# Low half of x formed in PSUM by TensorE instead of by a subtraction on VectorE, in the first stage of an attention and two-MLP kernel

### What does this kernel compute?

```python
for t in range(S):                       # B, H, S, D = 4, 8, 768, 48
    state = f[:, :, t, :, None] * state + einsum('bhd,bhe->bhde', k[:, :, t], v[:, :, t])
    y[:, :, t] = einsum('bhd,bhde->bhe', q[:, :, t], state)       # f = sigmoid(f_logit)
x = y as (B, S, H * D)                   # 4 x 768 x 384
u = x + (x.T @ U @ V).T                  # rank 32, over the sequence
x = u + relu(u @ w_ch1) @ w_ch2          # 384 -> 1536 -> 384
h = gelu(x @ w_in); u, v = halves of h   # 2 x 512
x + (u * (w_sg @ (layer_norm(v) * g_ln) + b_sg)) @ w_out
```

### Which lines change?

For five of the six chunks of the first stage the low half no longer comes from VectorE. TensorE turns x once right behind the turning of k, and ScalarE copies out the high half; after the scores TensorE turns x a second time into the same bank and adds the product of a matrix with -1 on its diagonal (made once, from the identity) with the high half. ScalarE copies the sum out as the low half. The first turning moves from behind the scores to ahead of the filling products and the scores, and on ScalarE the copy of the high half moves ahead of `seed`. The sixth chunk and the later phases stay as they were.

```diff
-def split_hi(nc, out, src, func=ACT.Copy):
-    return nc.scalar.activation(out, src, func)
+def split_hi(nc, out, src, func=ACT.Copy, scale=1.0):
+    return nc.scalar.activation(out, src, func, scale=scale)
...
+            def lo_of_x(n):                                   # ScalarE
+                act.wait_ge(x_less, n + 1)
+                split_hi(nc, xs[1][:, n % NC, :], y_bank(n)[:, 0:C]).then_inc(x_lo, 1)
+
+            def minus_one():
+                act.wait_ge(const_ready, 3)
+                split_hi(nc, minus[:, :], ident[:, :], ACT.Copy, -1.0).then_inc(minus_ready, 1)
...
                 gate(1)
+                minus_one()
                 for n in range(NC - 1):
                     if n:
                         keep_xT(n - 1)
                     rows_of_kd(n)
+                    if n:
+                        hi_of_x(n - 1)
                     seed(n + 1)
                     exp(n + 2)
                     if n:
-                        hi_of_x(n - 1)
+                        lo_of_x(n - 1)
                     gate(n + 2)
...
                 hi_of_x(NC - 2)
+                lo_of_x(NC - 2)
                 keep_xT(NC - 1)
...
                     decay_q(n + 1)                            # VectorE
-                    if n:
-                        lo_of_x(n - 1)
                     update_state(n)
...
                 grow_k(NC)
-                lo_of_x(NC - 2)
                 lo_of_piece(0)
...
+            def less_x(n):                                    # TensorE
+                pe.wait_ge(minus_ready, 1)
+                pe.wait_ge(x_hi, n + 1)
+                for i in range(CT):
+                    nc.tensor.matmul(y_bank(n)[:, i * P:(i + 1) * P], xT[:, i, n % NC * P:(n % NC + 1) * P],
+                                     ident[:, :], start=i == 0, stop=False, is_transpose=True)
+                nc.tensor.matmul(y_bank(n)[:, 0:C], minus[:, :], xs[0][:, n % NC, :], start=False, stop=True)\
+                    .then_inc(x_less, 1)
...
                 for n in range(NC):
                     if n:
+                        turn_x(n - 1)
                         fill_scores(n)
                     scores_of(n)
                     if n:
-                        turn_x(n - 1)
+                        less_x(n - 1)
                     fill_output(n)
                     output_of(n)
```

More of the change, by code:

```diff
@@ L88, in attention_and_first_mlp @@
         causal = sb("causal", [P, P])
+        minus = sb("minus", [P, P], F32R)
         ps_sc = ps("ps_sc", [P, 2, 512])
@@ L107, in attention_and_first_mlp @@
         x_hi, x_lo = sem("x_hi"), sem("x_lo")
+        minus_ready, x_less = sem("minus_ready"), sem("x_less")
         U_in, V_in = sem("U_in"), sem("V_in")
```

### What did one profiled run look like?

One profiled execution on the slowest core, in us unless ns is written; L12 is line 12 of the kernel. 1 busy time (PEld: TensorE's weight loads), 2 busy tenths in 40 slices (PEclk: granted clock), 3 DMA queues, 4 the chain that ended last, 5 costly groups with the idle time before them and its releaser, 6 DMA issues. The chain is left out here.

```text
span 705.1 us, 13107 instructions
## 1 busy us (share of the span) xinstructions
PE 692.4 (98%) x5507; PEld 662.8 (94%) x5507; DVE 408.2 (58%) x731; ACT 238.0 (34%) x436; POOL 82.6 (12%) x95
## 2 busy tenths in 40 slices
PE   8999999999999999999999999899999999999997
PEld 7988999999999999999999999799989999998996
DVE  7979946647556557656525232286563555656244
ACT  6556524315423315323204122173033205213210
POOL 1112000000000000000000212134032003203000
PEclk9999999999999999999999999999999999999999
DMA  8992122212113212110002300530030030000001
GB/s 250 292 278 60 59 66 68 75 55 90 55 56 91 65 42 90 56 40 35 1 1 79 112 34 1 185 118 1 34 101 1 1 125 11 1 34 34 0 1 68
DMA packets 28427, 48.83 MB, mean 69 GB/s; under 512 B 3040, under 2 KB 14528, under 8 KB 28368
## 3 DMA queue, kind: packets, MB, share of 16 engines
q1 hardware_dynamic: 25168, 43.27, 20.0%
q10 hardware_dynamic: 3200, 4.72, 1.9%
HBM read 38.54 MB, written 9.44 MB: 68 GB/s over the span
## 5 line engine op out<-in xcount | busy, mean ns | idle before, releaser
L47 PE MATMUL ps_m<-hid_h,w_h 128*128 128x384 f32 x288 | 98.4, 342 | 0.0
L47 PE MATMUL ps_m<-uT_h,w_h 128*128 128x384 f32 x288 | 97.9, 340 | 0.0
L49 PE MATMUL ps_m<-hid_h,w_l 128*128 128x384 f32 x288 | 96.4, 335 | 0.0
L49 PE MATMUL ps_m<-uT_h,w_l 128*128 128x384 f32 x288 | 96.4, 335 | 0.0
L48 PE MATMUL ps_m<-uT_l,w_h 128*128 128x384 f32 x288 | 96.3, 334 | 0.0
L48 PE MATMUL ps_m<-hid_l,w_h 128*128 128x384 f32 x288 | 96.2, 334 | 0.0
L518 DVE SCALAR_TENSOR_TENSOR hid_l<-ps_m,hid_h 128x384 fp32r<-128x384 f32 x96 | 52.7, 554 | 58.0 <-ACT hid_h L41 58.0
L41 ACT ACTIVATE hid_h<-ps_m 128x384 fp32r<-128x384 f32 x96 | 46.7, 491 | 100.5 <-PE ps_m L49 100.4
L47 PE MATMUL psum<-w_sgT_h,vn_h 128*128 128x384 f32 x192 | 64.1, 334 | 0.0
L48 PE MATMUL psum<-w_sgT_l,vn_h 128*128 128x384 f32 x192 | 64.1, 334 | 0.0
L49 PE MATMUL psum<-w_sgT_h,vn_l 128*128 128x384 f32 x192 | 64.1, 334 | 0.0
(11 more groups left out here) (155 smaller groups left out, 1431.3 us busy)
## 6 DMA issues: line engine op xcount, KB each, us to landing
fkq<-fkq_dram SPq DMA_DIRECT2D x71, 224.0 KB, 3.0
v<-v_rows_dram SPq DMA_DIRECT2D x24, 256.0 KB, 3.9
w_raw<-moe_w_ch_dram SPq DMA_DIRECT2D x8, 576.0 KB, 6.6
x_dram<-stage ACTq DMA_DIRECT2D x8, 576.0 KB, 3.0
out_dram<-o_sb SPq DMA_DIRECT2D x24, 192.0 KB, 1.9
x_a<-x_dram SPq DMA_DIRECT2D x2, 1152.0 KB, 6.5
w_sgT_raw<-moe_w_sgT_dram SPq DMA_DIRECT2D x6, 384.0 KB, 6.2
x_b<-x_dram SPq DMA_DIRECT2D x2, 1152.0 KB, 7.5
```

The costliest lines, as they stand in the source:

```text
L47: nc.tensor.matmul(out, lh, rh, start=start, stop=False)
L49: return nc.tensor.matmul(out, ll, rh, start=False, stop=stop)
```

### What were the times without the change?

| | |
|---|---|
| time, median of 3 (lowest, highest) | 706.09 us (705.59, 707.99) |
| profiled execution: its time, its span | 706.82 us, 705.1 us |
| TensorE (PE) busy | 692.4 us, 98% |
| VectorE (DVE) busy | 408.2 us, 58% |
| ScalarE (ACT) busy | 238.0 us, 34% |
| GpSimd (POOL) busy | 82.6 us, 12% |
| granted TensorE clock | 0.996 |

### What was expected?

TensorE was taken to bound the first stage; 0.56 us of new work and about 0.25 us of waiting, together 0.8 us a round, 4.1 us in five, gave 706.1 + 4.1 = 710.2 us, range 708.5 to 711.7.

### Faster or slower?

About level: a run takes 0.5% more time than it did.

The changed kernel took 709.86 us (median of 6 runs, 708.98 to 711.52); the kernel before, run beside it, 707.56 us (median of 6, 705.59 to 707.99). The ratio is 1.005 with a 95% interval of 1.0037 to 1.0063, which is 2.6 to 4.5 us slower (3.5 us at 1.005). The span of the profiled execution is 707.4 us, its time 709.11 us.

The account below looks back on a forecast made before the run.

Parts of the forecast that it names:

- TensorE as the bound, and VectorE as the one that waits: First stage: TensorE sets the pace, VectorE idles 0.16 us a round for it; five subtractions of 0.55 us less buy nothing.
- The price of the second turning and the product: First stage, each of five rounds: the second turning and the product with minus identity hold TensorE 0.56 us.
- The wait for the copy of xT: First stage, first turning directly behind the turning of k: with the handover about 0.25 us of waiting per round.
- Nothing behind the stage absorbs the delay: The mixing after the first stage is TensorE's too and starts from its last output, so all 4.1 us stay.
- The strongest way to the other side: First stage: VectorE's chain sets the round, up to 0.55 us less each, 2.7 us in all; faster by over 0.3%: 0.05.

### Why was the prediction right?

**The main cause.** The kernel became slower because TensorE, which sets the pace of the first stage, got 0.56 us more work and 0.22 us of waiting in each of five rounds, one round for each chunk of 128 tokens. The round grew from 6.97 to 7.74 us, and the first stage from 39.57 to 43.41 us, 3.84 us. The time grew by 3.5 us (2.6 to 4.5). With the work of the filling products, which nobody reads, cut in the changed kernel, and nothing else altered, the round fell by what was cut: to 7.30 us with three of six made tiny (0.44 us cut), to 7.06 us with three left out (0.67 us cut). So it is occupancy of TensorE that costs, and not a chain of data through the new copies.

**TensorE as the bound, and VectorE as the one that waits: right.** VectorE was busy 19.06 of 20 us, nearly as much as TensorE, so its share alone would have told little. The deciding row was its 0.16 us of idle time ahead of the state addition, ended by TensorE. With the five subtractions taken off VectorE and nothing added on TensorE (ScalarE copied x again, so that no low half was formed), the kernel took 706.89 us against 706.74 us, the first stage 39.57 us as before, and that idle time grew from 0.16 to 0.62 us. The whole benefit of the change, 2.7 us less work on VectorE, was worth nothing that the runs could tell from zero (0.6 us less to 0.8 us more).

The Trainium skill, page "Perfetto Trace Analysis", section "Identifying the Most-Contended Engine", says that the engine with the highest occupancy is to be optimized first, and that for TensorE the share of peak flops and the busy share of the weight loads show the headroom, matmul busy time not being a good measure of how close it is to the roofline. Here matmul time pointed the right way, 20.00 us against 19.06 us, but by 5% only, and the weight loads, busy for 18.36 us, would have pointed to VectorE. The firmer evidence was that TensorE's groups ran on without a gap, each starting by the end of the one before (the filling products at 27.82 us, when the turning of k ended at 27.98 us), while VectorE waited in every round.

**The price of the second turning and the product: right.** It was taken from the turning of the sixth chunk and the first product of the mixing, 0.56 us, and the new work holds TensorE for 0.56 us. Its worth to the kernel is somewhat less: taken out of the changed kernel, it saved 0.46 us a round (7.74 to 7.28 us), as the filling products behind the 48-row scores then took 0.10 us longer to get to the state products.

**The wait for the copy of xT (ScalarE's copy of the output, which the turning reads): right, 0.22 us for about 0.25 us.** The turning stood behind the scores before, when the copy was long done; ahead of them it meets the copy still running. With only this move, and no second turning, the first stage was 1.54 us longer than before: 0.22 us a round for the wait, and 0.10 us for the filling products behind the scores.

**Nothing behind the stage absorbs the delay: right.** The 3.84 us of the first stage stood unchanged up to the second MLP: the turning of the sixth chunk is 3.94 us later (0.10 us of it because the stage began that much later), and so is the first product of the second MLP (453.19 against 449.26 us). From there on the two executions differ by a lower granted clock of TensorE in the one of the kernel before (0.67 over 5 us, which cost 1.6 us), in a place that the change doesn't touch. That time won or lost in the stage reaches the end was seen in two executions without it: with three filling products made tiny in the changed kernel, TensorE's last product started at 700.06 us and not at 702.00 us.

**The size.** 4.1 us were forecast and 3.84 us lost in the first stage, because a round grew by 0.77 us and not by 0.81 us (0.56 + 0.25). The forecast of 710.2 us started from 706.1 us; the runs beside the changed kernel gave 707.56 us for the kernel before and 709.86 us for the changed one. That 709.86 us lies so near to 710.2 us is in part luck: from 707.56 us the same 4.1 us would have given 711.7 us, the upper end of the range; the base was 1.5 us too low, and the medians grew by 2.30 us only.

**The strongest way to the other side, 703.4 us, did not come.** It needed VectorE's chain to set the round. In the changed kernel VectorE waits 0.89 us for the state products and 0.41 us for the scores in every round, both times for TensorE.

### What carries over to other kernels?

When two engines are nearly full, look for the one that waits for the other: a short idle time that repeats every round, here 0.16 us, says more than shares of 95 and 100%. Work moved off the waiting engine onto the other bought nothing here and cost nearly its full price there, 0.46 of 0.56 us a round. Products that only fill time count as work as soon as the engine that runs them sets the pace: before work is moved onto such an engine, its fillers have to go by the same amount, and a move of an instruction to an earlier place should be held against the end of what it reads.

### What did the runs show of the hardware?

With three filling products fewer a round in the changed kernel, which are 30 TensorE matmuls fewer in the profile (5497 against 5527), the last product of TensorE started 3.3 us sooner and the last wait, for TensorE's sequencer, grew from 0.5 to 3.4 us, so that the kernel still took 708.97 us. With the count kept and the three products made tiny, the wait was 0.5 us. The kernel before, with 5507, waited 0.5 us as well. So the long wait came with one length of the instruction stream out of three; it did not come with the tiny products, which shortened the first stage by 2.21 us. How it comes about was not tried. The Trainium skill, page "Runtime: NRT & Kernel Launch", section "Instruction fetch mechanics", says that an engine's instructions are fetched in blocks, and that a taken branch to a place outside the blocks at hand waits for a fetch. The program does end with a branch around a fallback, so this may be it; no run here shows it.

After the same pause of 2.2 us ahead of the second MLP, TensorE's granted clock was 0.67 over 5 us in one profiled execution, of the kernel before, and 1.00 in another, of the changed kernel. In the first, 512-column products started 0.42 us apart for a while (450.17, 450.59, 451.02 us), at the lower level of 1.2 GHz; in the other they were 0.23 us apart (453.50, 453.73 us), at 2.4 GHz. It cost 1.6 us, some 40% of the 3.84 us under study, in a place that the change doesn't touch. Comparing one profiled span with another would have shown 2.3 us for a loss of 3.84 us.
